# The mixture-of-experts rows gathered in four segments and turned in 32x32 blocks by VectorE

### Which function is being tuned?

```python
# x: 2304 tokens x 512; w_gate 512 x 8; w1 8 x 512 x 1024; w2 8 x 1024 x 512
logits = x @ w_gate
expert_idx = np.argmax(logits, axis=1)
...                                   # probs = softmax(logits)
gate_w = probs[np.arange(N), expert_idx]
for e in range(E):
    mask = expert_idx == e
    xe = x[mask]
    h = np.maximum(xe @ w1[e], 0.0)
    ye = h @ w2[e]
    out[mask] = gate_w[mask, None] * ye
```

### Which lines change?

The tokens' gates move from `y_rows` to a tensor of their own and are gathered by themselves. For the slots from the fifth (`s >= DEEP`) the row of a token is seen as four segments of 128 columns; for segment q, partition 32r+i takes segment r of token 32q+i, so four indirect DMAs fill the tile, each with 512 B per partition. VectorE turns the tile in 32x32 blocks straight into PSUM (`turn_rows`), and TensorE's transposes for these slots go. The indices take a way over DRAM (`slot4` stored and loaded again with the quarters along the free axis). The rows of the first four slots are still transposed by TensorE, now with a stride of four columns, and w1 is loaded in the matching order. The quarters 2 and 3 of expert 1 (its w2) are subtracted by VectorE in place of GpSimd.

```diff
+            sp.wait_ge(slot4_ready, 1)
+            sp.dma_start(slot_rows[:, DEEP:SLOTS], slot4[:, DEEP:SLOTS]).then_inc(slot4_stored, 16)
+            sp.wait_ge(slot4_stored, 16)
+            for r in range(GROUPS):
+                sp.dma_start(slot4_of[r * SQ:(r + 1) * SQ, :, DEEP:SLOTS],
+                             slot_rows[:, DEEP:SLOTS].rearrange("(q i) s -> i q s", q=GROUPS)).then_inc(slot4_in, 16)
...
+            def gather_segments(s):
+                pool.wait_ge(xsT_psum, done(s - DEEP + 1))
+                if s == DEEP:
+                    pool.wait_ge(slot4_in, 16 * GROUPS)
+                    g.tensor_scalar(seg_idx[:, :, DEEP:SLOTS], slot4_of[:, :, DEEP:SLOTS], segment[:], None, ALU.add).then_inc(seg_ready, 1)
+                    pool.wait_ge(seg_ready, 1)
+                for q in range(GROUPS):
+                    nc.gpsimd.indirect_dma_start(
+                        out=xs[s % DEEP][:, q * P:(q + 1) * P], out_offset=None,
+                        in_=y_rows.rearrange("n (r w) -> (n r) w", r=GROUPS),
+                        in_offset=bass.IndirectOffsetOnAxis(ap=seg_idx[:, q, s:s + 1], axis=0)).then_inc(xs_in[s % DEEP], 16)
...
             subtract_high(1, 0)
-            gather(DEEP)
-            for i in range(1, PARTS):
-                subtract_high(1, i)
+            subtract_high(1, 1)
+            gather_segments(DEEP)
+            pool.wait_ge(gates_stored, 32)
+            for s in range(HEAD, DEEP):
+                gather_gates(s)
...
             for s in range(LEAST):
-                ahead = s + DEEP - 1
-                if DEEP < ahead < LEAST:
-                    gather(ahead)
+                ahead = s + DEEP
+                if ahead < LEAST:
+                    if ahead > DEEP:
+                        gather_segments(ahead)
+                    gather_gates(ahead)
...
                 scatter(s)
...
-                    last = nc.tensor.transpose(ps[:, bank, k * P:(k + 1) * P], xs[u][:, k * P:(k + 1) * P], ident[:])
+                    last = nc.tensor.transpose(ps[:, bank, k * P:(k + 1) * P], xs[u][:].rearrange("p (m k) -> p k m", k=KD)[:, k, :], ident[:])
...
-            def slot_tile(s, v, loads, left=2, here=None):
+            def slot_tile(s, v, left=2, here=None):
...
-                if left >= 2:
-                    rows_T(s + 2, (v + 2) % DEEP, loads)
...
+            def turn_rows(s, s4, landed):
+                dve.wait_ge(xs_in[s4], landed)
+                dve.wait_ge(xsT_ready, done(s))
+                v.transpose(ps[:, X_BANK, :].rearrange("p (k q i) -> p q k i", k=KD, q=GROUPS),
+                            xs[s4][:].rearrange("p (q j k) -> p q k j", q=GROUPS, j=SQ)).then_inc(xsT_psum, 1)
...
+            subtract_early(2, 1)
             rows_lo(3, 1)
+            subtract_early(3, 1)
...
-            def slot_tile(s, v4, stored, left=2):
+            def slot_tile(s, v4, group, left=2):
+                if left >= 2:
+                    turn_rows(s + 2, (v4 + 2) % DEEP, 16 + 16 * GROUPS * (group + (v4 + 2) // DEEP))
...
```

More of the change, by code:

```diff
@@ L80 @@
 GATES = 16
-ROW = D + GATES
+SQ = 32
+GROUPS = P // SQ
 LEAD = 6
@@ L174, in build @@
 def build(nc, qT, kT, vW, w_gate, w_val, w_out, rms_g, wg2, wg2T, w1, w2, out):
-    y_rows = nc.dram_tensor("y_rows", [N, ROW], F32, kind="Internal").ap()
+    y_rows = nc.dram_tensor("y_rows", [N, D], F32, kind="Internal").ap()
+    gate_rows = nc.dram_tensor("gate_rows", [N, GATES], F32, kind="Internal").ap()
+    slot_rows = nc.dram_tensor("slot_rows", [P, SLOTS], F32, kind="Internal").ap()
     xT_rows = nc.dram_tensor("xT_rows", [KD, P, N], F32, kind="Internal").ap()
@@ L207, in build @@
         tile_no = r.take("tile_no", SLOTS)
+        segment = r.take("segment", 1)
         e_rank = r.take("e_rank", E)
@@ L311, in build @@
         tiles = rb.take("tiles", E)
-        xs = [rb.take(f"xs{u}", ROW) for u in range(DEEP)]
+        xs = [rb.take(f"xs{u}", D) for u in range(DEEP)]
         assert rb.at <= squares_at
@@ L325, in build @@
         gidx, sidx = rb.take("gidx", SLOTS, dt=U32), rb.take("sidx", SLOTS, dt=U32)
+        slot4, gate_of = rb.take("slot4", SLOTS), rb.take("gate_of", DEEP, GATES)
         yT_last = Region(lo_at[0]).take("yT_last", LATE, KD * P)
@@ L338, in build @@
         h2T_hi, h2T_lo = wr_.take("h2T_hi", KF2, P, dt=F32R), wr_.take("h2T_lo", KF2, P, dt=F32R)
+        slot4_of, seg_idx = wr_.take("slot4_of", GROUPS, SLOTS), wr_.take("seg_idx", GROUPS, SLOTS, dt=U32)
         assert wr_.at <= dense_end
@@ L357, in build @@
         part_in = [sem(f"part_in{i}") for i in range(PARTS)]
+        gate_in, slot4_ready, slot4_stored, slot4_in, seg_ready = [sem(f"gate_in{u}") for u in range(DEEP)], sem("slot4_ready"), sem("slot4_stored"), sem("slot4_in"), sem("seg_ready")
         xs_in, o_out = [sem(f"xs_in{u}") for u in range(DEEP)], [sem(f"o_out{u}") for u in range(DEEP)]
@@ L529, in store_rows @@
                 sp.wait_ge(ysb_ready, done(TILES[c + 1]))
-                sp.dma_start(y_rows[STARTS[c]:STARTS[c + 1], 0:D].rearrange("(t p) d -> p t d", p=P),
+                sp.dma_start(y_rows[STARTS[c]:STARTS[c + 1], :].rearrange("(t p) d -> p t d", p=P),
                              ysb[c][:]).then_inc(y_stored, 16)
@@ L546, in load_expert @@
                 for i in parts:
-                    rows_, w = (KD // 2, w1) if i < 2 else (KF2 // 2, w2)
+                    if i < 2:
+                        rows_, w = KD // 2, w1[e].rearrange("(p k) f -> p k f", p=P)
+                    else:
+                        rows_, w = KF2 // 2, w2[e].rearrange("(k p) f -> p k f", p=P)
                     k = slice(i % 2 * rows_, (i % 2 + 1) * rows_)
                     sp.dma_start(half_of(EW_raw, i, e).rearrange("p (k f) -> p k f", k=rows_),
-                                 w[e].rearrange("(k p) f -> p k f", p=P)[:, k, :]).then_inc(part_in[i], 16)
+                                 w[:, k, :]).then_inc(part_in[i], 16)
             store_rows(NCH - 2)
@@ L721, in _ @@
             link(g.tensor_scalar(ones_b[:], ident[:], 0.0, 1.0, ALU.mult, ALU.add))
+            for r in range(GROUPS):
+                link(g.memset(segment[r * SQ:(r + 1) * SQ, :], float(r - GROUPS)))
             opt = dict(allow_small_or_imprecise_dtypes=True)
@@ L766, in _, with gather_gates, gather @@
                 square(c)
-            def gather(s, tokens=N):
+            def gather_segments(s):
[9 more added lines that the diff above has]
+                        in_offset=bass.IndirectOffsetOnAxis(ap=seg_idx[:, q, s:s + 1], axis=0)).then_inc(xs_in[s % DEEP], 16)
+            def gather_gates(s, tokens=N):
                 if s >= DEEP:
                     pool.wait_ge(osb_ready, done(s - DEEP + 1))
+                nc.gpsimd.indirect_dma_start(
+                    out=gate_of[:, s % DEEP, :], out_offset=None, in_=gate_rows[0:tokens, :],
+                    in_offset=bass.IndirectOffsetOnAxis(ap=gidx[:, s:s + 1], axis=0)).then_inc(gate_in[s % DEEP], 16)
+            def gather(s, tokens=N):
                 nc.gpsimd.indirect_dma_start(
@@ L792, in _ @@
             pool.wait_ge(y_stored, 16 * (NCH - 1) + 16)
+            for s in range(HEAD):
+                gather(s, EARLY * P)
             pool.wait_ge(gates_stored, 16)
             for s in range(HEAD):
-                gather(s, EARLY * P)
+                gather_gates(s, EARLY * P)
             subtract_high(0, 1)
@@ L799, in _ @@
             pool.wait_ge(y_stored, 16 * NCH + 16)
-            pool.wait_ge(gates_stored, 32)
             for s in range(HEAD, DEEP):
@@ L812, in _ @@
             for s in range(LEAST):
-                ahead = s + DEEP - 1
-                if DEEP < ahead < LEAST:
-                    gather(ahead)
-                elif ahead >= LEAST:
+                ahead = s + DEEP
[3 more added lines that the diff above has]
+                    gather_gates(ahead)
+                else:
                     with pool.If(used > ahead):
-                        gather(ahead)
+                        gather_segments(ahead)
+                        gather_gates(ahead)
                 scatter(s)
@@ L824, in last_rows @@
                     with pool.If(used > s + 1):
-                        if s + DEEP - 1 < SLOTS:
-                            with pool.If(used > s + DEEP - 1):
-                                gather(s + DEEP - 1)
+                        if s + DEEP < SLOTS:
+                            with pool.If(used > s + DEEP):
+                                gather_segments(s + DEEP)
+                                gather_gates(s + DEEP)
                         scatter(s)
@@ L989, in store_gates @@
                 act.wait_ge(gates_made, count)
-                rows_ = y_rows[t.start * P:t.stop * P, D:ROW].rearrange("(t p) d -> p t d", p=P)
+                rows_ = gate_rows[t.start * P:t.stop * P, :].rearrange("(t p) d -> p t d", p=P)
                 act.dma_start(rows_, gate[:, t, :]).then_inc(gates_stored, 16)
@@ L1443, in _ @@
```

(32 more changed lines are left out.)

### Where does the old version spend its time?

The page is one execution under the profiler, slowest core; times in us unless marked ns, Lnnn a source line. Parts: engine busy times, 40 slices in busy tenths (PEclk is TensorE's granted clock), DMA queues, the critical chain, the costliest instruction groups (busy, mean ns, idle before and its releaser), DMA issues.

```text
span 800.4 us, 13696 instructions
## 1 busy us (share of the span) xinstructions
PE 791.0 (99%) x4500; PEld 679.4 (85%) x4500; DVE 440.8 (55%) x871; ACT 297.9 (37%) x640; POOL 228.6 (29%) x234
## 2 busy tenths in 40 slices
PE   9999999999999999999999999999999999999996
PEld 8999999988888888888888899988888888888885
DVE  7989535636554476534665378716235535564351
ACT  7988743121131211212121123435343533633430
POOL 5585998026000360004300000053811111111110
PEclk9999999999999999999999999999999999999999
DMA  8998860020000300002000021344444643764100
GB/s 247 303 315 275 318 266 1 1 92 1 1 0 1 106 0 1 1 0 93 1 1 0 1 111 49 112 143 163 158 159 149 235 157 137 257 218 173 57 15 26
DMA packets 42173, 86.88 MB, mean 109 GB/s; under 512 B 6462, under 2 KB 14910, under 8 KB 41600
## 3 DMA queue, kind: packets, MB, share of 16 engines
q1 hardware_dynamic: 35600, 75.41, 27.2%
q0 software_dynamic: 3360, 10.40, 3.7%
q10 hardware_dynamic: 3152, 0.26, 0.3%
HBM read 72.54 MB, written 14.30 MB: 109 GB/s over the span
## 4 chain that ended last, share of the span: by engine, by line
PE 96%; DMA 3%; issue 1%; SPq 0%; DVE 0%; POOL 0%; ACT 0%; POOLq 0%; ACTq 0%; DVEq 0%
PE ps L1194 28%; PE ps L1196 28%; PE ps L1195 28%; PE ps L1127 3%; PE ps L1348 2%; PE ps L1162 2%; DMA kt<-kT 2%; PE ps L1147 1%; PE ps L1266 1%; PE ps L1121 1%; DMA qraw<-qT 0%; DMA out<-osb,sidx 0%; PE ps L1376 0%; PE ps L1370 0%; POOL qbd L614 0%
## 5 line engine op out<-in xcount | busy, mean ns | idle before, releaser
L1194 PE MATMUL ps<-xn_hi,GV_hi 128*128 128x512 f32 (+1 forms) x384 | 144.7, 377 | 0.0
L1196 PE MATMUL ps<-xn_hi,GV_lo 128*128 128x512 f32 (+1 forms) x384 | 144.3, 376 | 0.0
L1195 PE MATMUL ps<-xn_lo,GV_hi 128*128 128x512 f32 (+1 forms) x384 | 144.2, 376 | 0.0
L1590 DVE TENSOR_TENSOR ps<-silu,ps 128x512 f32<-128x512 f32 (+1 forms) x60 | 38.7, 645 | 114.8 <-PE ps L1196 113.0
L1619 DVE CUSTOM_DVE_ANT_0 ps<-ysb,wrb 128x512 f32<-128x512 f32 x120 | 88.7, 740 | 15.4 <-ACT ysb L931 1.6
L920 ACT ACTIVATE silu<-ps 128x512 f32<-128x512 f32 (+1 forms) x60 | 33.3, 555 | 165.5 <-PE ps L1196 140.7
L926 ACT ACTIVATE h_hi<-ps 128x512 fp32r<-128x512 f32 (+1 forms) x60 | 33.4, 556 | 159.1 <-DVE ps L1590 159.1
L1196 PE MATMUL ps<-Wo_hi,h_lo 128*128 128x512 f32 x216 | 84.5, 391 | 0.0
L1195 PE MATMUL ps<-Wo_lo,h_hi 128*128 128x512 f32 x216 | 84.4, 391 | 0.0
L1194 PE MATMUL ps<-Wo_hi,h_hi 128*128 128x512 f32 x216 | 84.2, 390 | 0.0
L1194 PEld LDWEIGHTS ps<-xn_hi,GV_hi 128*128 128x128 f32 x384 | 72.1, 188 | 11.7
(11 more groups left out here) (201 smaller groups left out, 1502.7 us busy)
## 6 DMA issues: line engine op xcount, KB each, us to landing
EW_raw<-w SPq DMA_DIRECT2D x32, 1024.0 KB, 7.0
vt<-vW SPq DMA_DIRECT2D x16, 512.0 KB, 5.2
kt<-kT SPq DMA_DIRECT2D x47, 96.0 KB, 5.0
qraw<-qT SPq DMA_DIRECT2D x15, 288.0 KB, 5.6
xT_rows<-xo SPq DMA_DIRECT2D x12, 288.0 KB, 6.0
raw_out<-w_out SPq DMA_DIRECT2D x3, 1024.0 KB, 7.8
xraw<-xT_rows SPq DMA_DIRECT2D x3, 1024.0 KB, 7.1
y_rows<-ysb SPq DMA_DIRECT2D x3, 1024.0 KB, 4.9
```

The lines of the kernel that those rows point to most:

```text
L1194: nc.tensor.matmul(out, a_hi, b_hi, start=start, stop=False)
L1195: nc.tensor.matmul(out, a_hi, b_lo, start=False, stop=False)
L1196: return nc.tensor.matmul(out, a_lo, b_hi, start=False, stop=stop)
L1590: nc.vector.tensor_tensor(hid, sil, hid, ALU.mult).then_inc(h_ready, 1)
```

### How long did it take before?

| what | before |
|---|---|
| median of 3 executions (lowest to highest) | 801.7 us (801.65 to 801.96) |
| profiled execution: time, span | 802.21 us, 800.4 us |
| TensorE busy, share of the span | 791.0 us, 99% |
| VectorE, ScalarE, GpSimd busy | 440.8, 297.9, 228.6 us |
| chain that ended last | TensorE 96%, DMA 3%, issue 1% |
| granted TensorE clock | 0.998 of full speed |

### What did the forecast say?

The prediction took TensorE to bound the kernel in the expert tiles, with other engines in its shadow. Its sum: 801.7 - 7.5 (transposes gone) + 2.0 (stall) = 796.2 us, range 794.0 to 799.6.

### Faster or slower?

About level: a run takes 0.16% more time than it did.

The changed kernel takes 803.42 us (median of 20), the kernel before 802.01 us (20, in the same sessions): the ratio is 1.0016, with a 95% interval of 1.0009 to 1.0022. It is slower by 0.16%, clear of noise, where a time 0.7% shorter was forecast.

A forecast was written before the change was run, and what follows sets the result against it.

The forecast's parts named there:

- Four transposes leave TensorE's queue in 17 tiles, 0.44 us each, 7.5 us: Tiles from the fifth on: without the four transposes of x rows TensorE saves 0.44 us a tile, 7.5 us in all.
- VectorE's turning costs 0.6 to 0.8 us and falls into a wait: Turning x rows on VectorE takes 0.6 to 0.8 us a tile, while VectorE waits for the hidden row, off the path.
- A stall of 1 to 4 us in the third tile, 2.0 us in the sum: Third tile: the first segment gather makes TensorE stall once, 1 to 4 us, entered as +2.0 us.
- The landing itself: First segment gather: GpSimd's four gathers end near 569.8 us and the rows land at 572 to 576 us.
- The w2 subtractions move to VectorE while it has room: The w2 subtractions leave GpSimd for VectorE while it has room; no cost was entered in the sum.
- Gathers run ahead, no later stall: After the third tile, perhaps a small stall in the next, then none: six 1.25 us gathers and scatters fit 12.3 us.
- The strongest way to the other side, late gathers in every tile at 0.6 us: Every tile: gathers land late against weight loads, VectorE holds TensorE back 0.6 us; about 806 us; slower given 0.09.

### Why was the prediction wrong?

Forecast were 796.2 us, 5.5 us less than before; measured were 803.42, 1.4 us more. The main cause: the change saves 8.3 us over the slots behind the third, as it should, and gives 8.1 us back in one place, the third expert slot, where VectorE came to the relu row's low parts 6 us late; 1.1 us more are lost at the kernel's end. With VectorE's order altered (the low parts ahead of the turning in the third and the fourth slot, the w2 subtractions behind the low parts) TensorE went on to the product behind the third slot at 578.0 us in place of 587.2, and the kernel took 798.78 us against 801.56 us of the kernel before, where the change as made was 0.16% slower.

- *Four transposes leave TensorE's queue in 17 tiles, 0.44 us each, 7.5 us.* Right, and a little low. From the third slot's end to the last one's the time fell from 215.1 to 206.8 us: 8.3 us for 16 tiles, since the transposes of the 17th left the third slot. The fourth slot went from 12.26 to 11.77 us, 0.49 us; and one slot that held a wait of TensorE before, 12.87 us long, was 11.78 us after.
- *VectorE's turning costs 0.6 to 0.8 us and falls into a wait.* It takes 1.09 us and is off the path in the other slots of the changed kernel, where TensorE shows no further wait.
- *A stall of 1 to 4 us in the third tile, 2.0 us in the sum.* This is the step that failed: place and kind were right, the size was not. It cost 8.1 us. By the starts of TensorE's products, against the kernel before, 0.8 us went to a first wait (0.69 us, for the rows behind the first w2 subtraction), 4.3 us to the wait for the low parts (4.53 us, less the transposes that no longer stand there), and 2.8 us to a product that ran mostly at half the granted clock. Three things were left out. First, the clock. Second, VectorE's sequencer works off its register loads in program order, 0.66 us each: four of them stood between the turning and the low parts, and turned a landing at 575.4 us, inside the forecast 572 to 576, into low parts at 577.9. Third, the next point.
- *The landing itself* came out right by luck. GpSimd had passed on the four gathers at 573.8 us and not at 569.8 as forecast (an index operation of 2.58 us was not counted, and one gather took 2.52 us in place of 0.95), and the rows were there 1.6 us after. With the subtractions away these gathers left 3.6 us earlier, counted from the second slot's end, and the rows landed no earlier.
- *The w2 subtractions move to VectorE while it has room.* Wrong, and put at no cost. The engine had idle time, but not in the order of its program: the second subtraction waits for ScalarE until 569.4 us, and eleven register loads that ran from 564.5 us before start only then. With the turning alone moved behind the low parts, these loads still held them up until 576.0 us, TensorE waited 3.3 and, a slot later, 2.0 us, and the kernel took 801.55 us, the time of before. With the subtractions alone moved back, the gather held the low parts up until 577.3 us, and it took 802.77 us. Two hold-ups lay one over the other, and taking away either one bought little.
- *Gathers run ahead, no later stall.* True of the changed kernel only because the first wait pushed everything back. With that wait gone, TensorE waited 1.81 us for the sixth tile in the fifth slot and again lost its clock, some 3.7 us together, and 0.8 us in a later slot; so the repair returned 0.51% and not the 1.0% that the third slot had cost.
- *Not foreseen:* the last scatter starts 3.76 us after the last scaled rows are begun, 1.55 us before; by the span's end 1.1 us of it are left. Removing code that was jumped over, and removing the jumps ahead of the last scatters, both left it at 3.76 us. The Trainium skill, in "Runtime: NRT & Kernel Launch" (Instruction fetch mechanics), states that a taken branch out of the loaded window stalls the fetch; with no jump there the wait stayed, so that rule does not explain it, and its cause stays open.
- *The strongest way to the other side, late gathers in every tile at 0.6 us:* not what happened; the other slots became shorter.

### What carries over to other kernels?

When work moves to an engine that has idle time, read where in that engine's program the waits stand: what matters is what is queued behind each wait, register loads included, and not the busy share. A wait ahead of a critical operation should be for something that is there already; if two waits lie in series, take both away before judging either. A single stall of the matrix engine can cost more than its length: behind a wait of 4.5 us the next product took 2.8 us more at the lower clock.

### What did the runs show of the hardware?

VectorE's subtraction with two inputs in SBUF and GpSimd's operations on SBUF held each other up. The subtraction takes 2.29 us, but 5.03 us when it was released during GpSimd's subtraction, which ended at 564.6 us; the index operation then took 2.58 us, and 0.53 us with VectorE's subtraction elsewhere. An indirect gather that GpSimd began during such a subtraction took 2.52 and 2.96 us in place of 0.95 us, ending about 0.8 us after the subtraction did. The Trainium skill, in "SBUF — State Buffer" (Who interferes with whom), states that such an operation of VectorE contends with GpSimd instructions that read SBUF, and the trace agrees, at 2.58 against 0.53 us. It infers that the making of DMA descriptors is left alone; the gathers here were held up all the same, but they also read their indices from SBUF, and no run shows which of the two was held.

The granted clock fell to 0.50 late in a wait of 4.5 us, and also in the fifth slot after one of 1.8 us, there only 1.3 us after the products had begun again. With the turning alone moved, a wait of 3.3 us left it at full speed, and one of 2.0 us in the next slot was followed by 0.50. So a wait's length alone does not tell what the clock will do.
